# Attention and two gated layers on one core: token blocks of 480 in the last two of six pairs

**Profiler page.** One profiled execution on the slowest core, in us unless ns is written; L12 is line 12 of the kernel. 1 busy time (PEld: TensorE's weight loads), 2 busy tenths in 40 slices (PEclk: granted clock), 3 DMA queues, 4 the chain that ended last, 5 costly groups with the idle time before them and its releaser, 6 DMA issues.

```text
span 1076.6 us, 13806 instructions
## 1 busy us (share of the span) xinstructions
PE 1070.7 (99%) x4856; PEld 900.5 (84%) x4856; DVE 818.0 (76%) x1254; ACT 577.1 (54%) x993; POOL 159.3 (15%) x164
## 2 busy tenths in 40 slices
PE   9999999999999999999999999999999999999998
PEld 8878888888888888888888888888888888999897
DVE  6998899986578786568777568777667878666877
ACT  7987665545454445455455455455445444555443
POOL 5441236500002110002210001111000221000000
PEclk9999999999999999999999999999999999999999
DMA  9623725354134334143333324333322433422430
GB/s 359 246 109 141 260 107 172 140 192 142 69 136 143 109 131 143 68 142 116 124 136 96 116 103 143 137 106 124 118 103 103 141 134 126 142 98 84 161 114 35
DMA packets 30438, 144.55 MB, mean 134 GB/s; under 512 B 3233, under 2 KB 4257, under 8 KB 30369
## 3 DMA queue, kind: packets, MB, share of 16 engines
q1 hardware_dynamic: 30368, 143.67, 38.1%
HBM read 119.14 MB, written 24.51 MB: 133 GB/s over the span
## 4 chain that ended last, share of the span: by engine, by line
PE 95%; ACT 2%; DVE 1%; DMA 1%; issue 0%; SPq 0%; ACTq 0%; DVEq 0%
PE ps L1212 31%; PE ps L1213 31%; PE ps L1216 31%; ACT sq L570 2%; ACT kq_split L567 1%; DMA kq_first<-in_kq_dram 1%; PE ps L1244 0%; DVE ps L849 0%; DVE w_in_lo L1018 0%; PE ps L1307 0%; PE ps L1308 0%; PE ps L1311 0%; SPq L365 0%; PE ps L1220 0%; DVE ring L1013 0%
## 5 line engine op out<-in xcount | busy, mean ns | idle before, releaser
L1212 PE MATMUL ps<-yx,ring 128*128 128x512 f32 (+1 forms) x504 | 195.2, 387 | 0.0
L1216 PE MATMUL ps<-yx,ring 128*128 128x512 f32 (+1 forms) x504 | 194.4, 386 | 0.0
L1213 PE MATMUL ps<-yx,ring 128*128 128x512 f32 (+1 forms) x504 | 194.4, 386 | 0.0
L978 DVE TENSOR_TENSOR gp<-blocks,gp 128x512 fp32r<-128x512 f32 (+1 forms) x192 | 129.4, 679 | 71.1 <-ACT blocks L652 69.9
L670 ACT ACTIVATE gp<-second 128x512 fp32r<-128x512 f32 (+1 forms) x144 | 89.2, 624 | 175.5 <-DVE second L990 173.4
L646 ACT ACTIVATE gp<-blocks 128x512 fp32r<-128x512 f32 (+1 forms) x144 | 89.1, 619 | 134.0 <-DVE blocks L947 110.5
L1212 PE MATMUL ps<-gp,wo_hi 128*128 128x512 f32 (+1 forms) x384 | 147.9, 385 | 0.0
L1213 PE MATMUL ps<-gp,wo_lo 128*128 128x512 f32 (+1 forms) x384 | 147.9, 385 | 0.0
L1216 PE MATMUL ps<-gp,wo_hi 128*128 128x512 f32 (+1 forms) x384 | 147.8, 385 | 0.0
L935 DVE TENSOR_TENSOR u<-ps,s 128x512 f32<-128x512 f32 (+1 forms) x120 | 81.3, 678 | 80.9 <-PE ps L1216 78.7
L1212 PE MATMUL ps<-vx,ring 128*128 128x512 f32 (+1 forms) x336 | 129.7, 386 | 0.3 <-DVE ring L1013 0.2
(11 more groups left out here) (135 smaller groups left out, 1735.6 us busy)
## 6 DMA issues: line engine op xcount, KB each, us to landing
ring<-weight_slots SPq DMA_DIRECT2D x100, 896.0 KB, 4.6
weight_slots<-ring SPq DMA_DIRECT2D x20, 896.0 KB, 4.6
kq_first<-in_kq_dram SPq DMA_DIRECT2D x18, 512.0 KB, 6.7
v_raw<-in_v_dram SPq DMA_DIRECT2D x10, 512.0 KB, 4.7
out_dram<-second SPq DMA_DIRECT2D x5, 1024.0 KB, 8.4
piece<-in_w_out_dram SPq DMA_DIRECT2D x14, 256.0 KB, 3.4
kq_more<-in_kq_dram SPq DMA_DIRECT2D x5, 512.0 KB, 7.5
w_in_raw<-in_w_in_dram SPq DMA_DIRECT2D x2, 1024.0 KB, 10.2
```

What stands on the lines that cost most here:

```text
L978: nc.vector.tensor_tensor(g_block(group, b, 1), block_tile(group, b), g_block(group, b, 0).bitcast(F32), ALU.subtract).then_inc(g_split, 1)
L1212: nc.tensor.matmul(acc, w_h, x_h, start=start, stop=False, skip_group_check=more)
L1213: nc.tensor.matmul(acc, w_l, x_h, start=False, stop=False, skip_group_check=more)
L1216: return nc.tensor.matmul(acc, w_h, x_l, start=False, stop=stop, skip_group_check=more)
```

**Starting point.**

| what | value |
|---|---|
| time, median of 3 runs | 1076.85 us (1076.72 to 1077.76) |
| the profiled execution's own time | 1078.52 us |
| its span | 1076.6 us |
| PE (TensorE matmul) busy | 1070.7 us, 99% of the span, 4856 matmuls |
| DVE busy | 818.0 us, 76% |
| ACT busy | 577.1 us, 54% |
| granted TensorE clock | 1.00 in all the span |
| chain of work that ended last | PE 95%, ACT 2%, DVE 1%, DMA 1% |
| mean recorded length of a matmul of 512, of 448 columns | 389 ns, 367 ns (they overlap in the pipeline) |
| last copy out of PSUM | starts at 1073.67 us, 0.62 us |

**Task.**

```python
def _attn_ref(q, k, v, tau):           # q, k, v: (1, 6016, 256)
    qn = q / (np.linalg.norm(q, axis=1, keepdims=True) + 1e-06)
    kn = k / (np.linalg.norm(k, axis=1, keepdims=True) + 1e-06)
    s = kn.transpose(0, 2, 1) @ qn / tau
    s = s - s.max(-1, keepdims=True)
    a = np.exp(s)
    a /= a.sum(-1, keepdims=True) + 1e-09
    return (v @ a).astype(np.float32)   # a is 256 x 256

def _moe_ref(x, w_in, w_out):           # 256 -> 2048 -> 256
    h = x @ w_in
    g = np.maximum(0.01 * h, h)
    return (g @ w_out).astype(np.float32)

def _moe2_ref(x, w_gate, w_val, w_out): # 256 -> 1536 -> 256
    gate = 1.0 / (1.0 + np.exp(-(x @ w_gate)))
    val = x @ w_val
    return (gate * val @ w_out).astype(np.float32)
```

**Change tried.**

`HALVES` becomes 512 in pairs 0 to 3 and 480 in pairs 4 and 5, where it was 512 in pairs 0 to 4 and 448 in pair 5. The number of tokens, of pairs and of instructions stays as it was. The function that finds a pair's tokens in the input and the output now adds up the blocks of the pairs ahead of it. The tiles in SBUF keep their places for 512 tokens.

```diff
-    HALVES = [HALF_MAX] * (PAIRS - 1) + [(N - 2 * HALF_MAX * (PAIRS - 1)) // 2]
+
+    HALVES = [HALF_MAX] * (PAIRS - 2) + [(N - 2 * HALF_MAX * (PAIRS - 2)) // 4] * 2
...
     def columns(x, p):
-        at = 2 * HALF_MAX * p
+        at = 2 * sum(HALVES[:p])
         return x[:, at:at + 2 * HALVES[p]].rearrange("(c p) n -> p c n", p=P)
```

**Predicted.** The prediction took TensorE as the bound (99% busy); pairs 4 and 5 would fall from 325.9 to 321.8 us, 4.1 us less, with 0.2 us more for last copies: about 1073.0 us. It predicted 1073.2 us, range 1072.0 to 1081.0.

**After the run.** The kernel needs nearly the same time, 0.24% more.

| | before | after |
|---|---|---|
| median time | 1076.88 us (11 runs, 1076.72 to 1077.76) | 1079.50 us (11 runs, 1079.37 to 1079.60) |
| profiled execution, own time / span | 1078.52 / 1076.6 us | 1079.59 / 1077.8 us |
| PE busy / DVE busy | 1070.7 / 818.0 us | 1071.6 / 818.3 us |

The ratio of after to before is 1.0024, 95% interval 1.0016 to 1.0032.

What follows compares the result with a forecast made beforehand.

Steps and rivals of the forecast that it cites:

- The wider last copies: Last copies and stores at the kernel's end, 7% wider: estimated at 0.2 us more, from the 0.62 us copy.
- 480 columns lie above it and pay only for their columns: Matmuls of pairs 4 and 5 after the change: 480 columns lie above the floor, spacing 212.8 ns.
- a floor of 203 to 207 ns: Pair 5's 448-column matmuls: work beside each matmul sets a least spacing of 203 to 207 ns; called the likeliest reading.
- The rival that I gave 0.26: Pairs 4 and 5: widths not 512 or 256 cost 5.4 ns more, 329.9 us, ending at 1081 us; slower had chance 0.26.
- the same straight line: Matmul spacing against columns, drawn through 256 (119 ns) and 512 (226.2 ns): 199.4 ns at 448 and 212.8 ns at 480.
- the halfway case: Pairs 4 and 5: spacing linear from 448 to 512 columns, so the time stays at 1077 us; same had chance 0.24.
- the 154.9 us for pair 5: Pair 5 before, 448 columns: 360 matmuls at 203.0 ns in h groups plus 396 at 206.5 ns in gate and value groups.
- 171.0 us for the pair of 512: Pair 4 before, 512 columns: 756 matmuls at 226.2 ns.
- its sum before, 325.9 us: Pairs 4 and 5 before the change: 171.0 us and 154.9 us together.
- Its sum after, 321.8 us: Pairs 4 and 5 after the change: 1512 matmuls at 212.8 ns, 4.1 us less than before.

**Why the prediction was wrong.**

What was right: TensorE sets the end (99% busy before and after, clock 1.00), the number of matmuls stays, and the whole effect hangs on the distance between matmul starts as a function of columns. The wider last copies were put at 0.2 us; the end behind the last matmul became 0.10 us longer. With the widths of the last two pairs put the other way round, 448 and then 512, the kernel took 1076.87 us against 1076.73 us for the kernel before beside it, so the place and the tail do not explain 2.6 us.

What failed first was the step "480 columns lie above it and pay only for their columns", with 212.8 ns. I had read the surplus at 448 columns as a floor of 203 to 207 ns in the stream. There is no such floor: the first stage of the kernel before already had matmuls of 256 columns, with weights of the same size, 119 ns apart, and in the same kernel with pairs of 384 and 320 columns the matmuls ran 173.3 and 146.7 ns apart. The surplus is a price of certain widths, and 480 pays more of it than 448 does. At 512, 384, 320 and 256 columns a matmul costs n / 2.4 + 13.3 ns (226.7 ns at 512); at 448 it costs 2.7 ns more, 202.7 ns, and at 480 3.3 ns more, 216.7 ns.

That is the main cause of the outcome. The change trades a pair of 512 columns and a pair of 448 for two of 480, so it gains or loses by where the spacing at 480 lies against the mean of the other two: (226.7 + 202.7) / 2 = 214.7 ns, and 480 takes 216.7, 2.0 ns more for each of 1512 matmuls. The sum with the measured spacings: before, 756 x 0.2267 + 756 x 0.2027 = 324.6 us; after, 1512 x 0.2167 = 327.6 us; 3.0 us more, where the two traces have 2.8 us more between the first matmul of pair 4 and the last one of the kernel (late steps where stages meet took 0.5 us before and 0.3 after). Put otherwise, one pair paid 2.7 ns before (2.0 us) and two pairs pay 3.3 ns now (5.0 us). The rival that I gave 0.26, a price of widths other than 512 and 256 that two pairs now pay, was the right mechanism; I had sized it at 5.4 ns, from a mean over both levels of 448, where by the same straight line 480 has 216.7 - 212.8 = 3.9 ns (0.5 of it because that line, read from short stretches, lay low: n / 2.4 + 13.3 ns gives 213.3 at 480). Its 1081 us came nearest to the measured 1079.5; the halfway case, spacing linear from 448 to 512, had 1077 and the forecast 1073.2.

A second step was off too: the 154.9 us for pair 5. It came from a trace in which the spacing at 448 rose from 202.7 to 206.7 ns after one late matmul at 1005.2 us. A second profile of the same kernel, 1076.79 us by its own time, keeps 202.7 ns to the end and has a span of 1074.9 us instead of 1076.6. So pair 5 costs 756 x 0.2027 = 153.2 us in an execution near the median. Of the 1.7 us that the prediction had too much, 1.3 are the upper spacing of 329 matmuls; the rest is that it gave this spacing to all 396 of the gate and value groups, and rounding. Its 171.0 us for the pair of 512 were 0.4 us too few, so that its sum before, 325.9 us, was 1.3 too high. Its sum after, 321.8 us, was 5.8 too low, and that is by far the larger error. The forecast of 1073.2 us also lies 0.2 above its own sum of about 1073.0. That the profiled execution's own time, 1078.52 us, lay 1.7 us above the median was in sight beforehand and should have been asked about; 1.3 us of it are this spacing, and in the same trace the pairs also began late, pair 5 by 0.46 us.

That it is TensorE's own affair, and not the other engines', was shown by a program with only the stream of products: 216.7 ns at 480 and 202.7 at 448 columns with VectorE and ScalarE idle, and the same with both reading PSUM all the time. With weights of 32 columns in place of 128, 480 fell to 213.3 ns, 448 stayed at 202.2 and 512 rose to 231.7; with weights of 96 columns 480 rose to 218.5. So the number of weight columns has a share in it. Narrower weights also write fewer PSUM partitions, and which of the two counts, and how, is open.

The Trainium skill's page "TensorE: Matmul & The Clock Gate", section "Back-to-back issue gap", says that the spacing in a stream of weight loads and matmuls is set by both operations. The run with narrow weights, whose loads were recorded with 188 to 108 ns, fits this without proving it: from 128 to 32 weight columns 480 went from 216.7 to 213.3 ns and 512 from 226.7 to 231.7. The same section gives N / 2.4 + 2.5 ns for a single warm matmul's gap, an estimate of 202.5 ns at 480 columns; the streams here have 213.3 ns at the best and 216.7 in this kernel, and the measurement decides.

**What to carry to other kernels.**

Where TensorE is full, a block width is a tuning parameter with a cost curve of its own: measure the spacing at the very width in a short stream before columns are moved between blocks, and do not interpolate between two widths. Here it paid to have as many blocks as possible at 512 columns, which pay no surplus, and only one at an awkward width: one pair of 448 gave 1076.9 us, 496 with 464 gave 1077.8 and two pairs of 480 gave 1079.5. And if the profiled execution's own time is not the median of its kernel, profile it again before its rows go into a sum.

**What the runs showed of the hardware that was not expected.**

- The spacing of float32 matmuls with weights of 128 x 128 loaded for each is not linear in the columns: n / 2.4 + 13.3 ns at 256, 320, 384 and 512 at a granted clock of 1.00, and 1.6 to 3.3 ns above that from 416 to 480.
- At 448 and at 496 columns there are two steady spacings, 202.7 or 206.7 and 220.0 or 223.3 ns. With a single late matmul the stream went from the lower one to the upper one (448 columns, at 1005.2 us of the first trace of the kernel before), and it stayed there to the end: 329 matmuls with about 4 ns more each, 1.3 us. In a second trace a late step at the same matmul changed nothing. After pauses of under 1 us 448 came back at 202.7 ns six times of six, after one of 54 us at 206.7 ns.
- Weight loads of 128, 96, 64 and 32 columns were recorded with 188, 161, 134 and 108 ns. The Trainium skill's page "TensorE: Matmul & The Clock Gate", section "LDWEIGHTS (loading the stationary operand)", gives columns / 1.2 ns; the slope agrees, (188 - 108) / 96 = 0.83 ns a column, and the records lie 81 ns above it. Narrower weights did not make the stream quicker throughout: 512 columns went from 226.7 to 231.7 ns with 32 weight columns.
